# Score products on 64x64 tiles, Gram jobs in pairs, masks on GpSimd, new job lists

## What was changed

- `st`, `gram` and `akv` are issued two jobs at a time, into two banks. The score product of a pair of heads, one 128x128 product with 128 columns, becomes four products of 64x64 tiles with 64 columns each, in four quadrants of the array.
- `gram` of kind 0 after step 0: ACT copies the bank to `gram_k`, and POOL multiplies `gram_k` by the mask in SBUF. Before, DVE did both in one instruction.
- `SHARED` goes from 2 to 6: ACT negates the lower Gram tiles in every step, DVE in none.
- `warm` jobs put products before the next job into its bank; nobody reads them, since the job overwrites the bank.
- All four job lists are new. The order of `v` and of `score` and `akv` slots changes with the pairing.

```diff
 """  (START, STEP, LATE, LAST: new lists, of which one stretch of STEP)
-gram:2:1:1:0 unsplit:1:0:0 y:0:1:2 eye:2:0:0 gram:2:0:0:0 y:0:1:3:0 gram:2:1:0 gram:2:1:1 gram:2:0:0 y:0:1:3 diag:1:0:0
-halve:2 gram:2:1:2:0 gram:2:1:3:0 gram:2:1:3 gram:2:1:2 gram:2:0:1:0 gram:2:0:1 mj:1:0:0:0 mj:1:0:1:0 mj:1:0:1 mj:1:0:0
-gram:2:0:3:0 gram:2:0:2:0 gram:2:0:2 gram:2:0:3 mt:1:0:0:0 mt:1:0:0 decays:2:0:3 decays:2:0:1 put:2 xt:0:1:0 pu:1:0:0
+fetch:1 sub:1 xn:0:1:0 sub:1 sub:1 y:0:1:0:0 y:0:1:1:0 y:0:1:1 y:0:1:2:0 y:0:1:0 sub:1 gram:2:1:0 unsplit:1:0:0
+eye:2:0:0 y:0:1:2 put:1 gram:2:0:0 xn:0:1:1 y:0:1:3:0 y:0:1:3 diag:1:0:0 gram:2:1:1 fetch:2 mj:1:0:1:0 mj:1:0:0:0
+halve:2 mj:1:0:0 split:2:0:0 mj:1:0:1 warm:0:0:4 gram:2:0:1 sub:2 mt:1:0:0:0 mt:1:0:0 mt:1:0:1:0 mt:1:0:1 sub:2 xt:0:1:1
...
-SHARED = 2
+SHARED = STEPS
+DOUBLE = ("st", "gram", "akv")
...
+            elif stage == "gram" and c == 0 and g:            # gpsimd
+                drain_of(pool, job)
+                grams = gram_k[:, lo:(b // 2 + 1) * 2 * NH:2, :]
+                nc.gpsimd.tensor_tensor(grams, grams, mask[:, :].unsqueeze(1).broadcast_to([128, NH, C]),
+                                        ALU.mult).then_inc(s_masked, 1)
...
-            elif stage == "gram" and c == 0:                  # vector
+            elif stage == "gram" and c == 0 and not g:
...
+            if stage == "gram" and c == 0:                    # scalar
+                fill_of(act, ("akv", g - 1, 0, 2 * (b // 2) + 1))
+                nc.scalar.copy(gram_k[:, lo:(b // 2 + 1) * 2 * NH:2, :],
+                               t[:, :].rearrange("p (h t) -> p h t", h=NH)).then_inc(drained[bank], 1)
...
+            if unread and lo == 0:                            # tensor
+                mm(t[:, 0:128 * unread], ident[:, :], ident[:, :].unsqueeze(1).broadcast_to([128, unread, 128]),
+                   start=True, stop=True)
+                unread = 0
...
+                for i in range(8):                            # gram
+                    n = b // 2 * NH + i
+                    for k in range(2):
+                        r = slice(C * k, C * k + C)
+                        for cc in range(2):
+                            into, half = ((k + cc) % 2, cc) if c else (cc, (k + cc) % 2)
+                            lasts[into] = mm(out[into][C * half:C * half + C, i, :], kb[r, n, cc, c, :],
+                                             at_chunks[r, n, cc, :], start=True, stop=True)
...
-                for i in range(lo, hi):                       # st
-                    last = mm(t[:, 128 * i:128 * i + 128], zt[:, c, n, :], rt[:, c, n, :, :], start=True, stop=True)
+                for i in range(8):
+                    n = 4 * b + i
+                    for half in range(2):
+                        for k in range(2):
+                            r, out = slice(C * k, C * k + C), slice(C * half, C * half + C)
+                            lasts[k] = mm(two[k][out, C * i:C * i + C], zt[r, c, n, out], rt[r, c, n, k, :],
+                                          start=True, stop=True)
```

More of the change, by code:

```diff
@@ L45 @@
 START = """
[L46 to L55, removed]
@@ L56 @@
-sub:2 sub:2 sub:2
+scan:1:0:1 warm:0:0:4 decays:1:0:3 scan:1:0:3 decays:1:0:2 weights:2:0:0 decays:1:0:1 scan:1:0:2 keys:1:0:2 ends:1:0:0
+scan:1:0:0 gram:1:1:1 decays:1:0:0 keys:1:0:3 gram:1:1:0 keys:1:0:1 at:2:0:0 ta:1:0:3 at:1:0:0 scan:2:0:2 keys:1:0:0
+fetch:0 scan:2:0:1 scan:2:0:0 scan:2:0:3 split:1:0:0 ta:1:0:1 sub:1 gram:1:0:0 ta:1:0:0 eye:1:0:0 tb:1:1:3 sub:1 halve:0
+gram:1:0:1 sub:1 ta:1:0:2 sub:1 sub:1 sub:1 tb:1:0:0 sub:1 sub:1 sub:1 sub:1 tb:1:1:0 sub:1 sub:1 tb:1:0:1 put:0 sub:1
+akv:1:0:0 keys:2:0:1 tb:1:0:3 sub:1 sub:1 keys:2:0:3 sub:1 ends:2:0:0 tb:1:0:2 fetch:1 tb:1:1:1 sub:1 sub:1 sub:1 sub:1
@@ L57 @@
+sub:1 tb:1:1:2 decays:2:0:0 decays:2:0:2 keys:2:0:2 decays:2:0:1 akv:1:0:1 decays:2:0:3 put:1 halve:1 sub:1 sub:1
+keys:2:0:0 sub:1 gram:2:0:0 sub:1 sub:1 gram:2:1:0 sub:1 sub:1 eye:2:0:0 sub:1 mj:1:0:1 gram:2:1:1 mj:1:0:0 mt:1:0:0
+sub:1 diag:1:0:0 sub:1 unsplit:1:0:0 split:2:0:0 sub:2 gram:2:0:1 mt:1:0:1 sub:2 sub:2 sub:2 pu:1:1:3 sub:2 sub:2
+pu:1:1:1 pu:1:1:2 sub:2 weights:3:0:0 warm:0:0:2 pu:1:0:2 pu:1:0:1 sub:2 pu:1:0:0 sub:2 sub:2 sub:2 sub:2 sub:2 pu:1:1:0
+sub:2 sub:2 pu:1:0:3 sub:2
 """
@@ L58 @@
 STEP = """
[L59 to L63, removed]
@@ L64 @@
-chunk:1:0:0 xt:0:0:0 sa:0:1:0 sa:0:1:1 sa:0:1:3 st:0:1:1:0 keys:2:0:0 st:0:1:1 sub:1 tb:1:0:2 sa:0:1:2 st:0:1:0:0
-st:0:1:3:0 keys:2:0:1 sub:1 st:0:1:0 st:0:1:2:0 st:0:1:2 keys:2:0:3 st:0:1:3 sub:1 halve:1 fetch:1 xn:0:1:0 sub:1
-xn:0:1:1 y:0:1:0:0 put:1 y:0:1:1:0 ends:2:0:0 y:0:1:2:0 y:0:1:1 y:0:1:0 gram:2:1:0:0 sub:1 fetch:2 sub:1 sub:1
-gram:2:1:1:0 unsplit:1:0:0 y:0:1:2 eye:2:0:0 gram:2:0:0:0 y:0:1:3:0 gram:2:1:0 gram:2:1:1 gram:2:0:0 y:0:1:3 diag:1:0:0
-halve:2 gram:2:1:2:0 gram:2:1:3:0 gram:2:1:3 gram:2:1:2 gram:2:0:1:0 gram:2:0:1 mj:1:0:0:0 mj:1:0:1:0 mj:1:0:1 mj:1:0:0
@@ L69 @@
-gram:2:0:3:0 gram:2:0:2:0 gram:2:0:2 gram:2:0:3 mt:1:0:0:0 mt:1:0:0 decays:2:0:3 decays:2:0:1 put:2 xt:0:1:0 pu:1:0:0
-pu:1:1:0 mt:1:0:1:0 mt:1:0:1 pu:1:0:1 split:2:0:0 decays:2:0:0 sub:2 sub:2 decays:2:0:2 pu:1:1:3 sub:2 pu:1:1:2 xt:0:1:1
-sub:2 pu:1:0:3 sub:2 sub:2 sub:2 sub:2 sub:2 pu:1:0:2 sub:2 sub:2 sub:2 pu:1:1:1 weights:3:0:0 chunk:1:1:0 sub:2 sub:2
+sat:0:0:0 akv:1:0:0 sub:1 scan:2:0:0 tb:1:1:2 sat:0:0:1 sa:0:0:1 ta:1:0:1 scan:2:0:2 ta:1:0:3 sa:0:0:2 st:0:0:1 st:0:0:0
+sa:0:0:0 ta:1:0:0 sa:0:0:3 tb:1:1:3 scan:2:0:3 akv:1:0:1 tb:1:1:0 tb:1:1:1 ta:1:0:2 tb:1:0:0 scan:2:0:1 tb:1:0:1 fetch:0
@@ new lines @@
+chunk:1:0:0 y:0:0:0:0 y:0:0:0 xn:0:0:1 y:0:0:1:0 xn:0:0:0 keys:2:0:2 sub:1 y:0:0:1 y:0:0:2:0 y:0:0:2 halve:0 ends:2:0:0
+sub:1 sat:0:1:0 sub:1 at:2:0:0 y:0:0:3:0 keys:2:0:0 sub:1 y:0:0:3 sat:0:1:1 xt:0:0:1 put:0 keys:2:0:3 sub:1 sa:0:1:0
+sub:1 st:0:1:0 xt:0:0:0 sub:1 sa:0:1:2 sub:1 tb:1:0:3 halve:1 keys:2:0:1 sa:0:1:3 sa:0:1:1 sub:1 tb:1:0:2 sub:1 st:0:1:1
+fetch:1 sub:1 xn:0:1:0 sub:1 sub:1 y:0:1:0:0 y:0:1:1:0 y:0:1:1 y:0:1:2:0 y:0:1:0 sub:1 gram:2:1:0 unsplit:1:0:0
+eye:2:0:0 y:0:1:2 put:1 gram:2:0:0 xn:0:1:1 y:0:1:3:0 y:0:1:3 diag:1:0:0 gram:2:1:1 fetch:2 mj:1:0:1:0 mj:1:0:0:0
@@ L72 @@
+halve:2 mj:1:0:0 split:2:0:0 mj:1:0:1 warm:0:0:4 gram:2:0:1 sub:2 mt:1:0:0:0 mt:1:0:0 mt:1:0:1:0 mt:1:0:1 sub:2 xt:0:1:1
+put:2 sub:2 pu:1:1:1 pu:1:1:0 sub:2 sub:2 decays:2:0:1 pu:1:0:0 pu:1:0:1 pu:1:0:3 decays:2:0:0 sub:2 pu:1:0:2 sub:2
+sub:2 sub:2 sub:2 decays:2:0:2 pu:1:1:2 decays:2:0:3 weights:3:0:0 xt:0:1:0 sub:2 chunk:1:1:0 pu:1:1:3 sub:2 sub:2 sub:2
 sub:2 sub:2
@@ L74 @@
 LATE = """
[L75 to L83, removed]
+halve:0 ta:1:0:1 sub:1 sat:0:0:0 sub:1 sub:1 ta:1:0:0 ta:1:0:2 sa:0:0:1 ta:1:0:3 sa:0:0:0 sub:1 tb:1:1:2 sub:1 fetch:0
@@ new lines @@
+tb:1:1:3 tb:1:1:1 sub:1 xn:0:0:1 sat:0:0:1 akv:1:0:0 st:0:0:0 sub:1 st:0:0:1 sub:1 tb:1:1:0 sa:0:0:3 sub:1 put:0 fetch:1
+sa:0:0:2 put:1 sub:1 sub:1 halve:1 akv:1:0:1 sub:1 y:0:0:2:0 y:0:0:1:0 xn:0:0:0 y:0:0:0:0 y:0:0:1 sub:1 sub:1 tb:1:0:3
+sub:1 fetch:2 unsplit:1:0:0 y:0:0:0 tb:1:0:0 y:0:0:2 sat:0:1:1 mj:1:0:1 chunk:1:0:0 sat:0:1:0 sa:0:1:2 y:0:0:3:0
+sa:0:1:3 y:0:0:3 sa:0:1:0 mj:1:0:0 st:0:1:0 xt:0:0:0 mt:1:0:0 sa:0:1:1 diag:1:0:0 st:0:1:1 mt:1:0:1 put:2 xn:0:1:0
+xt:0:0:1 pu:1:1:0 y:0:1:1:0 y:0:1:1 pu:1:0:2 y:0:1:2:0 y:0:1:0:0 tb:1:0:1 pu:1:1:2 y:0:1:0 y:0:1:3:0 xn:0:1:1 y:0:1:2
@@ L84 @@
+y:0:1:3 tb:1:0:2 pu:1:0:0 chunk:1:1:0 pu:1:1:3 pu:1:1:1 pu:1:0:3 pu:1:0:1 xt:0:1:0 halve:2 xt:0:1:1
 """
 LAST = """
-sat:0:0:0 sat:0:0:1 sa:0:0:1 st:0:0:0 sa:0:0:0 xn:0:0:0 sa:0:0:2 st:0:0:1 y:0:0:0 tables:0:0:0 sat:0:1:0 sa:0:0:3
-y:0:0:1 st:0:1:0 xt:0:0:0 xn:0:0:1 y:0:1:0 st:0:0:3 st:0:0:2 y:0:0:3 y:0:0:2 rows:0:0:0 sat:0:1:1 st:0:1:2 late:0:0:1
-st:0:1:1 xt:0:0:1 st:0:1:3 y:0:1:1 y:0:1:2 y:0:1:3 rows:0:0:1
+sat:0:0:0 sat:0:0:1 sa:0:0:0 sa:0:0:1 st:0:0:0 xn:0:0:0 sa:0:0:3 y:0:0:0 sa:0:0:2 warm:0:0:2 y:0:0:1 sat:0:1:0 st:0:0:1
@@ L89 @@
+st:0:1:0 xn:0:0:1 tables:0:0:0 y:0:0:3 xt:0:0:0 y:0:0:2 y:0:1:2 sat:0:1:1 y:0:1:0 st:0:1:1 xt:0:0:1 y:0:1:3 y:0:1:1
+rows:0:0:1 warm:0:0:2 warm:0:0:2 rows:0:0:0 late:0:0:1
 """
@@ L109, in jobs @@
                 solved[step] += 1
+            elif stage in DOUBLE:
+                out += [(stage, step, n[1], 2 * n[2] + k) for k in range(2)]
             else:
@@ L129, in attention_jobs @@
     return [("part", numbered[job[1]], *job[2:]) if job[0] == "part" else numbered.get(job, job) for job in order]
-SHARED = 2
+SHARED = STEPS
 COUNTED = ("scan", "decays", "keys")
-UNITS = {"ta": 4, "tb": 4, "gram": 8, "akv": 8, "mj": 16, "mt": 16, "pu": 4, "sat": 8, "sa": 4, "st": 4, "xn": 8, "y": 4, "xt": 8}
-NOT_PSUM = ("part", "chunk", "weights", "fetch", "halve", "put", "tables", "rows", "late", "scan", "at", "decays", "keys", "ends", "eye", "split", "sub", "unsplit", "diag")
+DOUBLE = ("st", "gram", "akv")
+UNITS = {"ta": 4, "tb": 4, "gram": 8, "akv": 8, "mj": 16, "mt": 16, "pu": 4, "sat": 8, "sa": 4, "st": 8, "xn": 8, "y": 4, "xt": 8}
```

(81 more changed lines are left out.)

## The computation

```python
for t in range(S):                                   # _attn_ref
    y[:, :, t] = np.einsum('bhd,bhde->bhe', rt, state)
    Sa = np.einsum('bhde,bhe->bhd', state, at)
    state_decay = state * wt[:, :, None, :] - np.einsum('bhd,bhe->bhde', Sa, bt)
    state = state_decay + np.einsum('bhd,bhe->bhde', vt, kt)
...
x = attn_out as (B, S, H * D)
x = _moe_ref(x)      # relu(x @ w_in), a 3-tap convolution, h * sigmoid(conv), @ w_out
return _moe2_ref(x)  # two FFTs, normalisation, relu(un @ w_ch1) @ w_ch2
```

## The kernel as it stood

| | us |
|---|---|
| median of 3 runs | 920.08 (915.43 to 921.69) |
| profiled execution: its time | 923.66 |
| its span | 921.6 |

### Its profile

How to read it: one execution, slowest core, us unless ns; L and a number is a source line. 1 busy time by engine, 2 the same in 40 slices (tenths; PEclk the granted TensorE clock), 3 DMA queues, 4 the chain that set the end, 5 groups by cost and what they waited for, 6 DMA issues and landing times.

```text
span 921.6 us, 26300 instructions
## 1 busy us (share of the span) xinstructions
PE 843.5 (92%) x11117; PEld 804.3 (87%) x11117; DVE 611.7 (66%) x1219; ACT 407.1 (44%) x784; POOL 168.8 (18%) x169
## 2 busy tenths in 40 slices
PE   1789989989989989899798999999999999999998
PEld 1679879879879888788797899999999999999998
DVE  8988878887686778524476747756477564775522
ACT  2575345355246346352464246623465234552311
POOL 2360660650750470231000000000000000000000
PEclk9779899889797889999899999999999999999999
DMA  9751753853853663337940010002000020000000
GB/s 313 230 187 49 273 195 117 281 187 117 288 180 109 221 211 88 79 108 248 376 173 1 5 48 22 1 1 75 1 22 1 1 74 6 16 2 1 22 22 22
DMA packets 58677, 100.79 MB, mean 109 GB/s; under 512 B 28529, under 2 KB 40562, under 8 KB 54898
## 3 DMA queue, kind: packets, MB, share of 16 engines
q1 hardware_dynamic: 58562, 99.11, 32.6%
HBM read 76.40 MB, written 22.70 MB: 108 GB/s over the span
## 4 chain that ended last, share of the span: by engine, by line
PE 41%; DVE 9%; ACT 1%; issue 1%; DVEq 0%; ACTq 0%
PE psum L1411 19%; PE psum L1471 10%; PE psum L1437 9%; PE psum L1491 2%; DVE stats L1280 1%; PE psum L1507 1%; DVE res L1290 1%; DVE hid L1226 1%; DVE res L1271 1%; DVE tok L1282 1%; DVE xn L1215 1%; DVE cv L1303 1%; DVE res L1272 1%; DVE cv L1301 1%; DVE gs L1221 0%
## 5 line engine op out<-in xcount | busy, mean ns | idle before, releaser
L1411 PE MATMUL psum<-xn,w 128*128 128x384 f32 x640 | 125.1, 339 | 0.2 <-DVE xn L1215 0.2
L1411 PEld LDWEIGHTS psum<-xn,w 128*128 128x128 f32 x640 | 110.5, 188 | 1.1 <-issue 0.6
L1411 PE MATMUL psum<-xs,w 128*128 128x384 f32 x512 | 97.1, 342 | 5.9 <-PEq L1622 3.6
L1411 PEld LDWEIGHTS psum<-xs,w 128*128 128x128 f32 x512 | 91.2, 193 | 6.3 <-issue 6.3
L1437 PE MATMUL psum<-w,gs 128*128 128x320 f32 x576 | 90.2, 311 | 4.2 <-DVE gs L1221 4.1
L1437 PEld LDWEIGHTS psum<-w,gs 128*128 128x128 f32 x576 | 86.5, 189 | 6.1 <-DVE gs L1221 6.1
L747 PE MATMUL bank<-at,kb 64*64 64x64 f32 x1536 | 56.8, 251 | 31.2 <-DMA xi<-in_xi 18.9
L747 PEld LDWEIGHTS bank<-at,kb 64*64 64x64 f32 x1536 | 51.6, 160 | 35.0 <-DMA xi<-in_xi 18.9
L556 DVE TENSOR_TENSOR inv<-inv,outer 128x31 f32<-128x31 f32 (+15 forms) x186 | 64.9, 349 | 6.4
L1301 DVE SCALAR_TENSOR_TENSOR cv<-hp,conv,cv 128x768 f32<-128x768 f32 x32 | 32.6, 1017 | 52.5 <-ACT cv L1112 52.5
L554 DVE TENSOR_TENSOR outer<-low,inv 128x31 f32<-128x31 f32 (+15 forms) x186 | 62.6, 336 | 5.2
(11 more groups left out here) (131 smaller groups left out, 1639.8 us busy)
## 6 DMA issues: line engine op xcount, KB each, us to landing
kb<-in_kb SPq DMA_DIRECT2D x24, 512.0 KB, 6.8
rt<-in_rt SPq DMA_DIRECT2D x12, 1024.0 KB, 7.2
w_in<-in_tables SPq DMA_DIRECT2D x13, 499.0 KB, 3.9
high_scratch<-w_in SPq DMA_DIRECT2D x13, 499.0 KB, 4.3
low_scratch<-w_in SPq DMA_DIRECT2D x13, 499.0 KB, 3.8
at<-in_a SPq DMA_DIRECT2D x6, 1024.0 KB, 5.3
zt<-in_vt SPq DMA_DIRECT2D x12, 512.0 KB, 8.7
w_in<-in_w SPq DMA_DIRECT2D x18, 260.0 KB, 4.4
```

The costliest lines, as they stand in the source:

```text
L1411: last = mm(ps[bank][:, 0:HALF], a[:, 128 * f:128 * f + 128], y[:, HALF * half:HALF * (half + 1)], start=(i == 0), stop=(i == len(every) - 1))
```

## Measured

Slower: a run takes 3.7% more time than it did.

| | median us | ratio to the kernel before, 95% interval |
|---|---|---|
| before | 920.88 (915.43 to 931.88, 4 runs) | |
| changed | 953.79 (946.36 to 957.67, 4 runs) | 1.0368 (1.0271 to 1.0466) |

The changed kernel is slower by 3.7%. The forecast was 900 us with a range of 880 to 922. A median here is of all executions, a ratio only of those that are not in the slower state (over 1.5% above the fastest of their kernel), so the two can differ by about a per cent.

What follows compares the result with a forecast made beforehand. PE, the busiest engine in the recurrence, was taken as the limit, through its records and its pauses. The terms summed as -10 - 3 - 8 + 4 - 3 = -20 us, giving 900 us, range 880 to 922.

Steps and rivals of the forecast that it cites:

- Scores: Recurrence: score products on 64x64 tiles take 1.5 us a pair of jobs, not 1.9; 24 pairs give back about 10 us.
- Gram and akv: Recurrence: these products keep their record counts and may gain some 3 us on PE from four quadrants.
- Clock: Recurrence: shorter PE pauses recover 8 us of a 28 us clock deficit; seven unread products cost about 4 us.
- DVE: Recurrence: DVE sheds lower Gram tiles and most masks, some 27 us; PE's shorter waits for it count 3 us.
- The way to the other side: Slower case, 930 us: score tiles at 35 ns add 9 us; ACT-POOL chain, paired banks open pauses; slower over 1%: 0.14.
- The order of the jobs: Recurrence: new job lists, together with unread products, shorten PE's pauses and may recover 8 us of clock deficit.

## Review

### Why the prediction was wrong

**The main cause.** The score product on four 64x64 tiles costs four times as many instructions. PE runs through them at 17 ns a record and so empties its instruction supply (at the pause at 301.85 us with the DMA engines full of data, share 1.03); it stops, in the middle of its products, until the next block of 256 instructions has landed, and then runs for some microseconds at half clock. In the changed kernel all 25 pauses of over 0.4 us that wait for no semaphore (60 to 445 us, 41.8 us in all) end at the edge of such a block; the kernel before has 8 of them, 8.3 us. With the score tiles alone put into the kernel before, it took 941.1 us, ratio 1.0288 (1.0100 to 1.0476); with the scores alone made whole again, the changed kernel fell from 953.8 to 936.6 us, ratio 1.0273 (1.0168 to 1.0378) in place of 1.0368 (1.0271 to 1.0466). With the loads of the recurrence cut to 16 columns each and the same instructions, the changed kernel took 915.8 us, 38 us less, while the kernel before took 919.9 us, as it did with its data.

**Scores: 1.5 us a pair of jobs in place of 1.9, 10 us back.** The products went the forecast way and further: 64 records in 1.1 us, so the 24 pairs save about 19 us (0.8 x 24). The step that failed is to book them as time gained. It took the rate of PE as the only limit and never asked what feeds it: the queue of instructions carries 99 blocks of 16 KB instead of 90, and in a run of tiles 256 instructions last about 2.2 us (128 records of 17 ns, a weight load with each) where 128-column products take 15 us for as many (128 of 119 ns). No block began sooner than 3.29 us after the start of the one before it in any trace (60 to 445 us). The Trainium skill, "Runtime: NRT & Kernel Launch", section "Instruction fetch mechanics", says that instructions come in blocks of 16 KiB, 256 instructions, and calls the cost of crossing into a new one "mostly hidden". The trace agrees on the size, 16,384 bytes, and on the 256: every one of these pauses ends at the same place of a count of 256. It does not agree on the cost, the 41.8 us above.

**Gram and akv: 3 us from four quadrants.** The direction was right and the size far too small for PE: gram in pairs fell from 26 to 18 ns a record, akv from 35 to 18, and with the pairing alone PE spent 40.4 us on gram in place of 56.8 and 15.8 on akv in place of 31.5. With the pairing alone the kernel took 917.6 us, ratio 1.0000 (0.9955 to 1.0044), so none of it is seen in the time. The Trainium skill, "TensorE: Matmul & The Clock Gate", Part 3 on packing small matmuls, has weight loads overlap running products only where the row group differs. That does not account for the fall seen here: the old loops already changed the row half with every product, the new gram loop does so with every second one, and its records still went from 26 to 18 ns. What four quadrants do better is not shown.

**Clock: 8 us recovered by shorter pauses and unread products, 4 us spent on the latter.** Wrong in sign. Between 60 and 440 us the granted clock fell from 0.91 to 0.82. A share of 0.18 below full speed over 380 us is 68 us of lost clock, against 34 before. The pauses got longer, not shorter. The unread products kept PE busy 10.5 us, not 4: each of the seven is two records. Without them the kernel took 962.0 us, within the noise of the changed kernel's 953.8, so neither a gain nor a loss is shown.

**DVE: 3 us.** The right way, and too low. PE's waits on DVE between 60 and 440 us fell from 15.6 to 6.9 us. With the masks and lower tiles put back on DVE the changed kernel took 965.3 us, so the move is worth about 11 us there, and more by the ratios (1.0604 and 1.0368).

**The way to the other side.** The prediction named 930 us by tiles at 35 ns a record and by new pauses of the chain over ACT and POOL. The tiles ran at 17 ns, putting the masks back made it slower, and taking banks two at a time lost nothing by itself (ratio 1.0000), so each of these was the wrong cause. That new pauses lower the clock was right; where they come from was missed.

**The order of the jobs**, which the sum trusted to shorten pauses: with the old order, and without the unread products, the changed kernel took 959.0 us, so the order is not what made it slow. The new end of the list does delay the mixers' first product, from 3.6 to 12.3 us after the recurrence. With the old end this wait was 2.7 us, but the recurrence ended later and the kernel took 948.5 us, not clearly less.

**What stays open.** Of a loss of 3.7%, the scores' tiles bring 2.9% (1.0% to 4.8%) when they are added, and 0.9% by the ratios, 17 us by the medians, when they are taken away. The rest is not split: it needs parts together, since the pairing alone is neutral. That a block comes late because it queues behind data is inferred, from the cut of the loads and the DMA share at the pauses. With the loads cut the pauses at a block edge were still 30.2 us, against 41.8, so most of the 38 us came otherwise: PE was busy 24 us less with the same instructions, at a granted clock of 0.88 in place of 0.82. Why the clock rose by so much is not shown.

### What to carry to other kernels

Before splitting a product into smaller tiles, count instructions as well as columns: here a rate of 256 PE instructions in 2.2 us, with large loads in flight, left PE without instructions. In the profile look for "issue" pauses inside a run of one group, between products with no semaphore, set them beside the transfers of the instruction queue and the DMA share, and number PE's instructions: pauses that all end at the same place of a count of 256 are the supply's. A pause on TensorE can cost twice, itself and the lower clock behind it (0.50 for 10 us behind the pause at 301.85), so a faster product can make a slower kernel.
